# Masking the scores before the Fourier sums, the folding and the gate work

**Trace summary.** One profiled execution on the slowest core, in us unless ns is written; L12 is line 12 of the kernel. 1 busy time (PEld: TensorE's weight loads), 2 busy tenths in 40 slices (PEclk: granted clock), 3 DMA queues, 4 the chain that ended last, 5 costly groups with the idle time before them and its releaser, 6 DMA issues. The chain is left out here.

```text
span 1132.4 us, 15567 instructions
## 1 busy us (share of the span) xinstructions
PE 1008.8 (89%) x6082; PEld 971.8 (86%) x6082; DVE 538.2 (48%) x1040; ACT 341.4 (30%) x515; POOL 29.9 (3%) x15
## 2 busy tenths in 40 slices
PE   0469799989969973999999999968999999999998
PEld 0348699979969863999999999968999999999998
DVE  6798877897973338332432422225223322331411
ACT  6636545655621113121122112124121220310310
POOL 0000000000000004000000000004000000000000
PEclk9859759779969895999999999999999999999999
DMA  4559777765757013602102101001001000100000
GB/s 151 150 152 301 221 226 224 208 196 156 196 145 281 22 44 100 223 29 84 33 22 69 42 28 63 15 23 43 15 8 46 24 14 21 42 21 15 6 22 21
DMA packets 96887, 104.79 MB, mean 93 GB/s; under 512 B 13121, under 2 KB 90433, under 8 KB 96834
## 3 DMA queue, kind: packets, MB, share of 16 engines
q1 hardware_dynamic: 96834, 104.07, 29.7%
HBM read 70.93 MB, written 33.11 MB: 92 GB/s over the span
## 5 line engine op out<-in xcount | busy, mean ns | idle before, releaser
L1125 ACT ACTIVATE hh<-mbank 128x384 fp32r<-128x384 f32 x192 | 94.5, 492 | 370.8 <-PE mbank L1309 370.8
L1218 DVE SCALAR_TENSOR_TENSOR hl<-mbank,hh 128x384 fp32r<-128x384 f32 x192 | 107.1, 558 | 200.9 <-ACT hh L1125 200.9
L1307 PE MATMUL mbank<-nTh,w1h 128*128 128x384 f32 x576 | 193.9, 337 | 0.7 <-DVE w1l L1240 0.7
L1308 PE MATMUL mbank<-nTl,w1h 128*128 128x384 f32 x576 | 193.2, 335 | 0.0
L1309 PE MATMUL mbank<-nTh,w1l 128*128 128x384 f32 x576 | 193.2, 335 | 0.0
L1307 PE MATMUL mbank<-w2h,hh 128*128 128x384 f32 x576 | 193.1, 335 | 0.0
L1309 PE MATMUL mbank<-w2h,hl 128*128 128x384 f32 x576 | 192.4, 334 | 0.0
L1308 PE MATMUL mbank<-w2l,hh 128*128 128x384 f32 x576 | 192.4, 334 | 0.0
L1307 PEld LDWEIGHTS mbank<-nTh,w1h 128*128 128x128 f32 x576 | 108.8, 189 | 1.5 <-issue 1.3
L1308 PEld LDWEIGHTS mbank<-nTl,w1h 128*128 128x128 f32 x576 | 108.8, 189 | 0.0
L1309 PEld LDWEIGHTS mbank<-nTh,w1l 128*128 128x128 f32 x576 | 108.7, 189 | 0.0
(11 more groups left out here) (152 smaller groups left out, 1320.7 us busy)
## 6 DMA issues: line engine op xcount, KB each, us to landing
kT<-k_turn SPq DMA_DIRECT2D x24, 384.0 KB, 3.6
qT<-q_turn SPq DMA_DIRECT2D x24, 384.0 KB, 4.4
q_turn<-w_raw SPq DMA_DIRECT2D x30, 192.0 KB, 4.4
k_turn<-t SPq DMA_DIRECT2D x24, 192.0 KB, 4.0
k_turn<-w_early SPq DMA_DIRECT2D x24, 192.0 KB, 4.6
u_scratch<-y_sb SPq DMA_DIRECT2D x24, 192.0 KB, 3.1
w_raw<-in_moe_w_ch SPq DMA_DIRECT2D x2, 2304.0 KB, 10.3
x_early<-u_scratch SPq DMA_DIRECT2D x4, 1152.0 KB, 10.0
```

The lines of the kernel that those rows point to most:

```text
L1125: nc.scalar.activation(hh[:, m, :], mm_bank[(g * (KF + TPG) + m) % 2][:, 0:TG], ACT.Relu).then_inc(h_high, 1)
L1218: nc.vector.scalar_tensor_tensor(out=hl[:, m, :], in0=mm_bank[(g * (KF + TPG) + m) % 2][:, 0:TG], scalar=0.0, in1=hh[:, m, :].bitcast(fp32 ...
L1307: nc.tensor.matmul(out, lh, rh, start=(n == 0), stop=False)
L1308: nc.tensor.matmul(out, lh, rl, start=False, stop=False)
```

**Old kernel.**

- time, median of 3 runs: 1131.13 us (1129.0 to 1136.8)
- the profiled execution's own time: 1134.15 us
- its span: 1132.4 us
- PE (TensorE matmul) busy: 1008.8 us, 89%
- DVE (VectorE) busy: 538.2 us, 48%
- ACT (ScalarE) busy: 341.4 us, 30%
- first and last score matmul: 43.4 and 381.7 us
- first and last mask of half a chunk's scores: 68.8 and 382.0 us

**Reference program.**

```python
for t in range(S):                       # B, H, S, D = 4, 8, 768, 48
    new_re = ar * S_re - ai * S_im
    new_im = ar * S_im + ai * S_re
    S_re, S_im = new_re + k_t (x) v_t, new_im
    y[:, :, t] = q_t . S_re              # attention output
u = x + real(fft(fft(x, axis=1), axis=2))  # x = y, heads side by side
x = u + relu(norm(u) @ w_ch1) @ w_ch2    # [4, 768, 384], hidden 1536
u = x + token_mixing(x)
out = u + relu(u @ w2_ch1) @ w2_ch2
```

**Change tried.** In VectorE's loop over chunks, `masked(m)` moves from behind the Fourier sums, the folding, the phases and the products to directly behind `advance_state(m - 1)`.

```diff
@@ -602,6 +602,7 @@
                 b, j = divmod(m, NCH)
                 if j:
                     advance_state(m - 1)
+                masked(m)
                 for n, i in added_at(m):
                     add_transform(n, i)
                 if b and j == 1:
@@ -612,7 +613,6 @@
                     products(stage_at[m, 4], range(2))
                 if (m, 5) in stage_at:
                     products(stage_at[m, 5], [2])
-                masked(m)
                 if (m, 0) in stage_at:
                     squared(stage_at[m, 0])
                 if (m, 1) in stage_at:
```

**Forecast.** It took VectorE as the limit between roughly 240 and 320 us, busy 72.5 of 80 us, TensorE close behind. Terms 8 + 4 - 5 gave about 7 us slower: 1138 us, within 1126 to 1150 us.

**After the run.** Run time went up by 2.4%.

The kernel became slower: 1158.13 us (1156.92 to 1162.88, 4 runs) against 1131.91 us for the kernel before (1129.0 to 1136.8, 4 runs). The ratio is 1.0235, 95% interval 1.0188 to 1.0282. The direction was forecast; the time lies outside the range.

What follows compares the result with a forecast made beforehand.

Steps and rivals of the forecast that it cites:

- The forecast of the phases: Gate phases, sines and turned keys come later, so the state update waits: 1 to 3 us per three-chunk cycle, about 8 us.
- The term on the other side: At the start, about 5 us won because the first mask no longer stands behind 9 us of phases.
- The gain at the start: About 5 us won at the start, the first mask no longer standing behind 9 us of phases.
- One of TensorE's waits for them, at 137 us: Products of keys come about 6 us later after the mask; this turned-key wait of 6.6 us grows by about 4 us.

**Why the prediction was wrong.**

**The main cause of the loss is that the mask went ahead of the Fourier sums and the folding.** With the mask behind the sums and the folding, and all else as changed, the kernel took 1140.7 us against 1137.4 us (ratio 1.0035, 0.9997 to 1.0074); with the whole change the ratio is 1.0235 (1.0188 to 1.0282), so this order makes 2.0 of the 2.35 per cent. The other way about, with the mask put back behind the gate phases but left ahead of four of a batch's six sums, of the folding and of the products, it took 1159.9 us (ratio 1.0187).

**The price is paid in part as waiting and in part as TensorE's clock.** I split each profile into the time in which TensorE stands, the time that it loses by running below full clock, and the rest, which is the same within 3 us. Between the kernels before and after the first two grow by 12.2 and 15.3 us. Between the changed kernel and the one with the sums ahead of the mask they differ by 4.9 and 17.8 us. The changed kernel's profile is of its longest run; with about 5 us taken off for that (an estimate) the clock is about 13 of 18 us. In the kernel with the mask put back behind the phases TensorE stood 1.1 us less than in the kernel before and lost 28.6 us more to the clock, and there every run shows it: the mean granted clock was 0.904 to 0.912 in its four runs and 0.922 to 0.928 in the seven of the kernel before beside them. How the order lowers the clock is shown only in part. Right behind the three gaps at the last chunks the changed kernel lost 9.4 us to the clock, and 3.0 us behind the two gaps of 1.1 us that were left with the sums ahead: that makes 6.4 of the 17.8 us.

**The step that failed: the forecast counted nothing for the Fourier sums behind the mask.** It followed only the phases. But TensorE's next transform waits until VectorE has added the sums before it. With the mask in front these come later, and TensorE stood for them five times, 7.4 us in all, where the kernel before shows no such wait. At the last chunk of a batch no state update covers the mask: about 2 us of standing each time. Only the order in these three steps was undone in one kernel, and its ratio was 1.0052.

**The second step that failed: waits were priced at their own length.** The forecast added idle times and left the granted clock out, although a stretch of the kernel before at 320 us already ran at a granted clock of 0.52 for 13 us, right behind a wait of 8.0 us for the mask. In the changed kernel the clock was 0.72 over the 12 us around the first gap of 2.05 us. With that gap filled by blank matmuls it stayed at 1.00. In all 12.8 us of blank work were added, and the kernel took 20.5 us more than the kernel before, where the changed one took 26.2 us more. The page "TensorE: Matmul & The Clock Gate" of the Trainium skill, section "HAM oscillation — how this bites in real kernels", says that a wait between bursts of matmuls can throttle the array again, so that each burst starts cold. The trace agrees for this gap and for the wait of 8.0 us; not every low stretch has such a wait before it, as the last section shows.

**The forecast of the phases was right in mechanism, and its sum came near by luck.** It had the phases some 5 us later, the sines and the turned keys behind them, and the state update waiting about 3.5 us. That came, but larger: the update waited 31.1 us for the keys in all (6.5 before), up to 8.8 us at once. The term on the other side was too small as well. I had counted only 5 us as won, and the waits for the mask that went were 22.2 us in the kernel before. It was to make the kernel about 7 us slower in sum; with the sums and the folding ahead of the mask and the phases behind it the kernel was 3.4 us slower (1140.7 against 1137.4), and the interval of its ratio just holds 1. The two misses nearly cancel.

**The gain at the start was smaller and did not last.** The first mask came at 58.9 instead of 68.8 us, but the mask of the third chunk only 3.7 us earlier (86.1 for 89.8 us), and by the fifth chunk the changed kernel was 2.3 us behind (116.5 for 114.2 us).

**The keys did not come back later from DRAM.** One of TensorE's waits for them, at 137 us, was to grow by 4 us. It shrank from 7.2 to 4.2 us, and all such waits together were 11.2 us before and 10.1 us after.

**Moving the wait did not remove it.** With the keys copied before the sines the update waited for the state step instead (14.4 us); with the state step ahead of the phases too, the transform waited 24.8 us for the folding. These kernels had ratios of 1.0108 and 1.0096. With the keys before the sines and the mask behind the sums and the folding the ratio was 0.9966 (0.9924 to 1.0007).

**What stays open.** With the mask behind the sums only at the last chunk of each batch the ratio was 1.0052; only everywhere else, 1.0014. Either half brings back most or all of the 2 points, so the loss needs the two together, and no count of waits explains that. With the keys copied before the sines TensorE even waited longer for the sums, 10.0 for 7.4 us, and the ratio was 1.0108. The clock may explain it, since it falls for stretches and not in proportion to the waits, but that is argued: some 11 of the 17.8 us of clock loss lie behind no gap for the sums, each kernel has one profile, and no run here shows what turns the clock. The sums and the folding were moved together in the kernel with ratio 1.0035; of their shares only the sums' in the last chunks was tested alone.

**What to carry to other kernels.**

When a piece of work is moved ahead on one engine, list every consumer of what it now precedes, also the small ones: here 1.3 us of mask in front of the short additions and the folding cost more than in front of 9 us of phases (ratio 1.0187 where it stood ahead of most sums and behind the phases, 1.0035 where it stood behind the sums and ahead of the phases). Price a new TensorE gap with the slow stretch behind it: here three gaps of 2 us were each followed by 3 us of clock loss. Split the span into idle time, clock loss and work, and when two kernels differ by more than their waits, look at the clock first. Compare the clock of all runs, not only of the profiled one. Put short work that TensorE waits for soonest at the head of the list, then the mask, then the gate work; here that only undid the loss, and no order tried was shown to be faster than the kernel before (the best ratio was 0.9966, 0.9924 to 1.0007).

**What the runs showed of the hardware.**

The low clock does not need a gap. In the changed kernel TensorE was busy without a pause for 17 us at half clock (the view of stretches):

```profile
279.00:296.00 17.00, 17.00 (x70) 15.59 (x70) 12.80 (x28) 1.65 (x3) 0.00 (x0) 0.51 0.46 137
```

The kernel before has such stretches too, at other places, while between 282 and 299 us it ran 140 matmuls in the same 17 us:

```profile
282.00:299.00 17.00, 17.00 (x140) 16.24 (x138) 16.73 (x38) 14.10 (x16) 0.00 (x0) 1.00 0.56 151
```

One such stretch costs 8.5 us, half of its length, as much as a whole row of waits. The section "HAM oscillation — how this bites in real kernels" of the Trainium skill's page "TensorE: Matmul & The Clock Gate" explains low clocks by waits. This trace does not bear that out for this stretch: in the 9 us before it, from 270 to 279 us, TensorE ran at a granted clock of 1.00 and was busy for 8.75 us, and nothing in these traces shows what began the fall. With the sums ahead of the mask the profile has such a stretch as well, so this one does not set the two kernels apart:

```profile
353.00:369.00 16.00, 16.00 (x63) 14.59 (x63) 3.73 (x8) 0.49 (x1) 0.00 (x0) 0.50 1.02 378
```
